# Attention decay totals: from VectorE to GpSimd

## The edit

The seven products of `totals` are taken out of VectorE's stream and put into a new stream on GpSimd, which has them unit by unit. GpSimd waits for MT (the sixth copy of ScalarE), from the second unit on also for the last scaling of the unit before, and between levels for itself. VectorE waits for GpSimd ahead of each scaling of the first half with size over 1 and once ahead of the chunk states; ScalarE waits for GpSimd's first product before it overwrites MT.

```diff
@@ -510,6 +510,8 @@
             def update(u, half, size, li):
 
                 lo, n = half * HN, HN // (2 * size)
+                if half == 0 and size > 1:
+                    ve.wait_ge(G.sem, G.at("totals", u, size))
                 tl = tot[size][:, lo // size:(lo + HN) // size].rearrange("p (n u) -> p n u", u=2)[:, :, ::-1]
                 kq = KQ[u % 2][:, lo:lo + HN]
                 if size == 1:
@@ -518,14 +520,6 @@
                 else:
                     kq = bass.AP(kq.tensor, kq.offset, [list(kq.ap[0]), [2 * size, n], [HU * S + size, 2], [1, size]])
                     tt(kq, kq, tl.unsqueeze(3).broadcast_to([HD2, n, 2, size]), ALU.mult, "scaled", u, half, li)
-
-            def totals(u):
-                ve.wait_ge(A.sem, A.at("component", u, 5))
-                for size in (1, 2, 4, 8, 16, 32, 64):
-                    tl = tot[size].rearrange("p (n u) -> p n u", u=2)
-                    nxt = tot[2 * size] if size < 64 else DEC[:, u % 2, :]
-                    tt(nxt, tl[:, :, 0], tl[:, :, 1], ALU.mult, "totals", u, 2 * size)
-                    settle()
 
             def unit(u):
                 nb = 0
@@ -553,9 +547,6 @@
                     ve.wait_ge(V.sem, V.at("scaled", u, half, li - 1))
                     update(u, half, size, li)
                     yield
-                if u + 1 < NU:
-                    settle()
-                    totals(u + 1)
                 yield
                 for c in range(NCH - 1):
                     nxt = states[:, c + 1, :, :]
@@ -564,6 +555,8 @@
                         ve.wait_ge(T.sem, T.at("chunk_state", u, c))
                         copy(nxt, ds, "state", u, c)
                     else:
+                        if c == 1:
+                            ve.wait_ge(G.sem, G.at("totals", u, CH))
                         decay = DEC[:, u % 2, :].rearrange("p (h c) -> p h c", h=HU)[:, :, c].unsqueeze(2).broadcast_to([HD2, HU, HD])
                         tt(nxt, states[:, c, :, :], decay, ALU.mult)
                         settle()
@@ -591,7 +584,6 @@
             settle()
             for _ in natural(0):
                 pass
-            totals(0)
             for u in range(NU):
                 woven(unit(u), natural(u + 1) if u + 1 < NU else iter(()))
 
@@ -634,6 +626,7 @@
                 yield
                 if u:
                     ac.wait_ge(V.sem, V.at("scaled", u - 1, 1, 1))
+                    ac.wait_ge(G.sem, G.at("totals", u - 1, 2))
                 for i in range(6):
                     take_turned(u, "decay", i)
                     if i % 2:
@@ -688,6 +681,18 @@
                 pass
             for u in range(NU):
                 woven(unit(u), natural(u + 1) if u + 1 < NU else iter(()))
+
+        def gpsimd_attention():
+            for u in range(NU):
+                po.wait_ge(A.sem, A.at("component", u, 5))
+                if u:
+                    po.wait_ge(V.sem, V.at("scaled", u - 1, 1, 7))
+                for size in (1, 2, 4, 8, 16, 32, 64):
+                    tl = tot[size].rearrange("p (n u) -> p n u", u=2)
+                    nxt = tot[2 * size] if size < 64 else DEC[:, u % 2, :]
+                    if size > 1:
+                        po.wait_ge(G.sem, G.at("totals", u, size))
+                    po.tensor_tensor(nxt, tl[:, :, 0], tl[:, :, 1], ALU.mult).then_inc(G.sem, G.tick("totals", u, 2 * size))
 
         def sync_attention():
             def load_natural(u, L, pairs, name):
@@ -740,6 +745,7 @@
         tensor_attention()
         vector_attention()
         scalar_attention()
+        gpsimd_attention()
         sync_attention()
```

## The computation

```python
mag = np.sqrt(a_re * a_re + a_im * a_im)
scale = np.minimum(mag, 0.999) / (mag + 1e-06)
a_re_n, a_im_n = (a_re * scale, a_im * scale)
for t in range(S):
    new_re = ar * S_re - ai * S_im
    new_im = ar * S_im + ai * S_re
    kv = np.einsum('bhd,bhe->bhde', k[:, :, t], v[:, :, t])
    S_re, S_im = (new_re + kv, new_im)
    y[:, :, t] = np.einsum('bhd,bhde->bhe', q[:, :, t], S_re)
```

## Baseline

| | before |
|---|---|
| median of three runs | 2942.01 us |
| the profiled execution | 2941.2 us, span 2939.9 us |
| PE busy | 2440.5 us (83%) |
| DVE (VectorE) busy | 1619.4 us (55%) |
| ACT (ScalarE) busy | 903.1 us (31%) |
| POOL (GpSimd) busy | 257.3 us (9%) |
| chain of waits | PE 73%, DVE 18%, issue 4%, ACT 3%, DMA 1% |

### One profiled run, no edit

How to read it: one execution, slowest core, us unless ns; L and a number is a source line. 1 busy time by engine, 2 the same in 40 slices (tenths; PEclk the granted TensorE clock), 3 DMA queues, 4 the chain that set the end, 5 groups by cost and what they waited for, 6 DMA issues and landing times.

```text
span 2939.9 us, 49938 instructions
## 1 busy us (share of the span) xinstructions
PE 2440.5 (83%) x22046; PEld 2161.6 (74%) x22046; DVE 1619.4 (55%) x2473; ACT 903.1 (31%) x1421; POOL 257.3 (9%) x199
## 2 busy tenths in 40 slices
PE   1455455455567999998999999999999999999999
PEld 1344344444465888866998999899999999999998
DVE  7977977887757988875333333333333333333333
ACT  3233133223227998871111111111111111111111
POOL 0000000000004666550000000000000000000000
PEclk8566566566568999999999999999999999999999
DMA  2021011011015000001000000000000000000001
GB/s 72 5 58 58 33 49 58 34 27 58 12 43 183 1 1 1 1 22 43 1 22 22 1 21 22 22 1 22 22 22 1 22 22 22 1 22 22 1 11 54
DMA packets 62279, 82.02 MB, mean 28 GB/s; under 512 B 27504, under 2 KB 44144, under 8 KB 62064
## 3 DMA queue, kind: packets, MB, share of 16 engines
q1 hardware_dynamic: 62064, 78.83, 8.4%
HBM read 64.67 MB, written 14.16 MB: 27 GB/s over the span
## 4 chain that ended last, share of the span: by engine, by line
PE 73%; DVE 18%; issue 4%; ACT 3%; DMA 1%; POOL 0%; SPq 0%; DVEq 0%; ACTq 0%; POOLq 0%
PE bank L781 22%; PE bank L783 22%; PE bank L782 22%; DVE KQ L417 6%; DVE W L417 5%; DVE entry L417 2%; PE bank L303 2%; PE bank L385 1%; DVE blk L546 1%; DVE QK L417 1%; PE bank L375 1%; ACT W L600 1%; PE bank L351 1%; PE bank L400 1%; ACT AT L603 1%
## 5 line engine op out<-in xcount | busy, mean ns | idle before, releaser
L1094 ACT ACTIVATE Hh<-bank 128x512 fp32r<-128x512 f32 x384 | 229.5, 598 | 1315.1 <-PE bank L783 1315.1
L1056 DVE SCALAR_TENSOR_TENSOR Hl<-bank,Hh 128x512 fp32r<-128x512 f32 x384 | 265.5, 691 | 520.3 <-ACT Hh L1094 520.0
L1062 DVE SCALAR_TENSOR_TENSOR acc<-bank,Pw,acc 128x384 f32<-128x384 f32 x384 | 237.4, 618 | 506.7 <-PE bank L783 506.7
L783 PE MATMUL bank<-W2h,Hl 128*128 128x384 f32 x1536 | 514.1, 335 | 0.0
L781 PE MATMUL bank<-W2h,Hh 128*128 128x384 f32 x1536 | 514.0, 335 | 0.0
L782 PE MATMUL bank<-W2l,Hh 128*128 128x384 f32 x1536 | 513.6, 334 | 0.0
L783 PE MATMUL bank<-x_rest,W1l 128*128 128x512 f32 x960 | 374.7, 390 | 0.0
L782 PE MATMUL bank<-x_rest,W1h 128*128 128x512 f32 x960 | 374.6, 390 | 0.0
L781 PE MATMUL bank<-x_rest,W1h 128*128 128x512 f32 x960 | 373.8, 389 | 0.0
L781 PEld LDWEIGHTS bank<-W2h,Hh 128*128 128x128 f32 x1536 | 288.4, 188 | 3.1
L782 PEld LDWEIGHTS bank<-W2l,Hh 128*128 128x128 f32 x1536 | 288.3, 188 | 3.1
(11 more groups left out here) (160 smaller groups left out, 3570.5 us busy)
## 6 DMA issues: line engine op xcount, KB each, us to landing
entry<-in_moe_w SPq DMA_DIRECT2D x32, 768.0 KB, 5.6
x_rest<-x_store SPq DMA_DIRECT2D x10, 768.0 KB, 8.4
entry<-in_a_re SPq DMA_DIRECT2D x8, 576.0 KB, 3.8
entry<-in_a_im SPq DMA_DIRECT2D x8, 576.0 KB, 4.9
entry<-in_q SPq DMA_DIRECT2D x8, 576.0 KB, 6.0
K<-in_k SPq DMA_DIRECT2D x8, 576.0 KB, 6.9
Vs<-in_v SPq DMA_DIRECT2D x8, 576.0 KB, 6.6
x_store<-yh SPq DMA_DIRECT2D x16, 288.0 KB, 3.5
```

What stands on the lines that cost most here:

```text
L783: return pe.matmul(out, al, bh, start=False, stop=last)
L1056: ve.scalar_tensor_tensor(out=Hl[hb][:, f, :], in0=bank[f][:, :], scalar=0.0, in1=Hh[hb][:, f, :].bitcast(F32), op0=ALU.max, op1=ALU.subtr ...
L1062: ve.scalar_tensor_tensor(out=row, in0=bank[4 + t][:, 0:D], scalar=Pw[:, n * PT + t, e:e + 1], in1=row, op0=ALU.mult, op1=ALU.add).then_in ...
L1094: ac.activation(Hh[hb][:, f, :], bank[f][:, :], ACT.Relu).then_inc(A.sem, A.tick("hidden_high", u, n, f))
```

## A guess before measuring

VectorE's scalings in turn with TensorE's small products were taken to set the attention's pace. Gain 0 of 35 us, GpSimd's passes hidden in VectorE's hole and waits up to 2.8 us gave 2942.5 us, range 2939.5 to 2947.

## Timing with the edit

Change in run time: +0.15%.

The changed kernel takes 2946.28 us (median of 20 runs, 2944.83 to 2950.65) beside 2941.89 us before (20 runs, 2938.78 to 2945.73) on the same chip. The ratio is 1.0015, with a 95% interval of 1.0009 to 1.0021: 4.4 us slower, small but clear of the noise.

A forecast was written before the change was run, and what follows sets the result against it.

The forecast's parts named there:

- The removed 35 us bring nothing: VectorE's totals after each unit's last scaling: removal only widens its idle hole from 5.57 to about 10 us; gain 0.
- GpSimd is fast enough, and its results are there long before use: GpSimd's totals per unit: some 9 to 10 us with handovers, ending 38 us before first use in the next unit.
- The seven waits per unit cost little: Waits added to VectorE in each unit, long fulfilled when reached: 0 to 0.05 us each, up to 2.8 us in all.
- GpSimd starts where VectorE did, and meets only short work: GpSimd's passes start after the last scaling, meeting state steps of 0.35 us and, in the first unit, some 10 us of `natural`.
- The way to the slower side that had been named: Added waits and VectorE slowed beside GpSimd: about 1 us per unit, 8 us in all, 2950 us; slower by over 0.2%: 0.08.

## Afterwards

### Why the prediction was right, and which term it mis-sized

The main cause of the measured 4.4 us is one pass of GpSimd out of eight, one for each unit of four heads. In the first unit nothing holds the totals back once ScalarE has copied the magnitudes MT, so GpSimd makes them from 38.66 to 45.88 us, while VectorE is in the middle of the first unit's phases and nothing else can be done until it is through. Two engines that both read the on-chip memory got in each other's way: two products of VectorE that take 1.03 us took 3.58, and 4.70 us were lost in all. With all eight passes on GpSimd, but the first held back until VectorE was idle, the kernel took 2944.26 us beside 2944.61 before; with only the first pass moved to GpSimd, as early as in the change, 2949.07 us beside the same 2944.61.

- **The removed 35 us bring nothing.** Right. VectorE's totals ran in time in which it had nothing else to do; its idle time before the first chunk state grew from 5.57 to 10.12 us in the same unit when they were gone, and with the first pass held back until VectorE was idle the kernel took 1.0000 (0.9991 to 1.0008) of the time before.
- **GpSimd is fast enough, and its results are there long before use.** Right, with a pass sized too long. It took 6.84 us where 9 to 10 were forecast: 1.79 ns per element in the largest product (2.75 us for 1536), where 2.5 had been taken from products in another stage of the program. The totals of the fourth unit were done at 376.10 us and first read at 417.30 us, 41 us later.
- **The seven waits per unit cost little.** Right as far as the runs can tell, and less than allowed for: up to 2.8 us was the estimate. With the totals left on VectorE and only the waits added, the kernel took 2945.40 us beside 2944.61 (ratio 1.0002, 0.9994 to 1.0011). In its trace the fifth unit began 421.40 us after the first, against 421.49 us without the waits, and the eighth 739.10 us, against 738.95.
- **GpSimd starts where VectorE did, and meets only short work.** This step failed, for the first unit. The prediction put every pass at the start that seven of them have, after the last scaling of the unit before. The first has no such scaling to wait for, and started 28 us earlier than VectorE had made the same totals (38.66 instead of 66.57 us). The prediction named some 10 us of overlap with the first unit's phase work, but gave it no price in the sum; it lasted 7.22 us and cost 4.70 us, against the 0.5 us by which the predicted time lay over the time before.
- **The time.** The forecast was 2942.5 us, range 2939.5 to 2947, most likely within 0.2%. Measured was 2946.28 us, inside the range near its upper end, and 0.15% slower. The way to the slower side that had been named, waits and contention of about 1 us in every unit, is not what happened: the loss is in one unit, and no part of it could be traced to the waits. That the time stayed in the range is partly luck: the cost that filled its upper end had no term in the sum.

What isn't settled is the share of TensorE's clock. The tail of the first unit, from its first chunk state to the next unit's first scaling, ran 2.27 us longer in the changed kernel's trace, at a granted clock of 0.76 instead of 0.90, with the same work. Later tails fell both ways. The medians go with the stalls by themselves: 4.4 us in the change for a stall of 4.70 us, 4.5 us with the first pass alone on GpSimd, and 8.8 us with the first pass made twice, for stalls of 4.70 + 4.5 us. In that last kernel's trace the lag behind the kernel before changed by only 0.20 to 0.69 us after the first unit had begun, so the step in the first tail does not come with the stall each time. No run held the clock still to separate the two.

### What to carry to other kernels

Work taken from an engine in a stretch where it then waits for another engine gains nothing, however busy it is on average: here 35 us were moved away for no measurable gain. A side engine that starts "as soon as its input is there" starts in the first round of a loop where no round before holds it back; look up each round's start, the first above all, and what the other engine does just then. If that meets critical VectorE work, a wait on GpSimd until VectorE's idle stretch can take the loss away; here it did so at no measurable cost (2944.26 us beside 2944.61).

### What the hardware showed that was not expected

By these times VectorE did not slow down in proportion beside GpSimd; it stood still for the rest of GpSimd's instruction. A product of VectorE issued 0.16 us after one of GpSimd took 3.10 us instead of 0.56 and ended 0.41 us after it, while GpSimd's own product was stretched only from 2.75 to 2.85 us. Of 7.22 us of GpSimd's first pass VectorE lost 4.70. When the pass was made twice, VectorE lost about 4.5 us more, although its instructions were then four times smaller. The stop is booked as busy time, so neither the waits nor the idle columns name it; the durations of equal instructions side by side do.
